# GpSimd's splits of x and of the early weights moved ahead of the add of the moved products; marks placed in two halves

### Which function is being tuned?

```python
# q, k, v: 2 x 8 x 768 x 64; proj: 64 x 6
q_bits = (einsum('bhsd,dk->bhsk', q, proj) > 0)      # k_bits alike; 6 bits make a bucket
mask = q_bucket[:, :, :, None] == k_bucket[:, :, None, :]
scores = where(mask, scale * q @ k.T, -1e9)
attn = softmax(scores)                                # denominator + 1e-9
x = attn @ v                                          # -> 1536 x 512 over all heads
h = x @ w_in                                          # 512 x 2048
x = (h * tanh(softplus(h))) @ w_out                   # 2048 x 512
h = x @ w_in2                                         # 512 x 1024
solu = h * softmax(h)
ln = (solu - mean) / sqrt(var + 1e-6) * g_ln
out = ln @ w_out2                                     # 1024 x 512
```

### What does the change do?

On GpSimd, the split of the early weights goes from after the add of the second head to before the add of the first head of the next turn; the split of x is parted from its scaling and goes to before the add of the second head. On the queue of SyncE, the load of the next weights goes from the end of a turn to the second head, behind the marks and the inverse row and ahead of v and the moved products. Each of the two DMAs of marks becomes two of half the columns, the first half sent at the end of the head before. Waits are added that keep the order.

```diff
@@ -185,7 +185,7 @@
 
             LOAD = 16
 
-            PLACED_HI, PLACED_LO, MARKED = 4 * 16, 2 * 16, 2 * 16
+            PLACED_HI, PLACED_LO, MARKED = 4 * 16, 2 * 16, 4 * 16
 
         NL = NF - NEARLY
         with ExitStack() as one:
@@ -439,13 +439,15 @@
                     for to in (k_hl[0:DH, s], k_hm[0:DH, s]):
                         sp.dma_start(to.bitcast(F32), qk_hi[DH:P].bitcast(F32)).then_inc(s_dh, 16)
 
-                def place_marks(i, s):
+                def place_marks(i, s, half):
                     if not exists(i, NHEAD):
                         return
-                    sp.wait_ge(s_mk, 2 * (i + 1))
+                    sp.wait_ge(s_mk, 2 * i + half + 1)
                     upto(s_sc, sp, QT * (i - 1))
-                    sp.dma_start(q_lm[DH:P, s].bitcast(F32), marks[0:DH].bitcast(F32)).then_inc(s_md, 16)
-                    sp.dma_start(k_hm[DH:P, s].bitcast(F32), marks[DH:P].bitcast(F32)).then_inc(s_md, 16)
+                    cols = slice(HALF * half, HALF * half + HALF)
+                    for to, rows in ((q_lm, slice(0, DH)), (k_hm, slice(DH, P))):
+                        sp.dma_start(to[DH:P, s, cols].bitcast(F32),
+                                     marks[rows, cols].bitcast(F32)).then_inc(s_md, 16)
 
                 def spread_inverse(i, h):
 
@@ -490,21 +492,23 @@
                         i = 2 * t + h
                         before = i - 1
                         pair = t if h else t - 1
-                        place_marks(i + 1, 1 - h)
+                        if i == 0:
+                            place_marks(i + 1, 1 - h, 0)
+                        place_marks(i + 1, 1 - h, 1)
                         if i == 0:
                             sp.dma_start(w_raw[:, 0, :], w1[0]).then_inc(wld[0], 16)
                             sp.dma_start(g_sb[:], g_ln).then_inc(c_g, 16)
                             sp.dma_start(w_raw[:, 1, :], w1[NEARLY + 1]).then_inc(wld[1], 16)
                         spread_inverse(before, 1 - h)
+                        if h == 1 and exists(t, NEARLY + 1) and t > 0:
+                            sp.wait_ge(s_el, t)
+                            sp.dma_start(w_raw[:, 0, :], w1[t]).then_inc(wld[0], 16)
                         load_v(i + 3, 1 - h)
                         move_pv(before, 1 - h)
                         spread_inverse_2(before, 1 - h, pair)
                         place(i + 2, h)
                         load_qk(i + 4, h)
-                    if exists(t, NEARLY):
-                        sp.wait_ge(s_el, t + 1)
-                        sp.dma_start(w_raw[:, 0, :], w1[t + 1] if isinstance(t, int) else w1[
-                            bass.ds(t + 1, 1)].rearrange("a p n -> (a p) n")).then_inc(wld[0], 16)
+                        place_marks(i + 2, h, 0)
                 for t in range(NPAIR):
                     body(t)
                 spread_inverse(NHEAD - 1, 1)
@@ -538,6 +542,8 @@
 
                     if not exists(i, NHEAD):
                         return
+                    if i % 2 == 0:
+                        upto(s_add, pool, i - 3)
 
                     pool.wait_ge(ldq[s], LOAD * (head + s))
                     pool.wait_ge(s_bits, i)
@@ -555,11 +561,16 @@
                     pool.wait_ge(s_lo, min(i + 4, NHEAD))
                     upto(s_vl, pool, min(i + 3, NHEAD))
                     upto(s_add, pool, i)
+
+                    if i % 2:
+                        upto(s_el, pool, min((i + 1) // 2, NEARLY))
+                    else:
+                        upto(s_xl, pool, i // 2)
                     pool.wait_ge(s_sh[h], LOAD * (i // 2 + 1))
                     pool.wait_ge(s_pe, GROUPS * (i + 1))
                     nc.gpsimd.tensor_tensor(x_f32[mine], pv_sb[mine, h], moved[mine], ALU.add).then_inc(s_add, 1)
 
-                def finish_x(t):
+                def scale_x(t):
 
                     if not exists(t, NPAIR):
                         return
@@ -568,6 +579,11 @@
                     x = x_f32[:].rearrange("p (j n) -> p j n", j=QT)
                     nc.gpsimd.tensor_tensor(x, x, inv_all[:].rearrange("p (n j) -> p j n", j=QT),
                                             ALU.mult).then_inc(s_xm, 1)
+
+                def split_x(t):
+
+                    if not exists(t, NPAIR):
+                        return
                     pool.wait_ge(s_xm, t + 1)
                     nc.gpsimd.tensor_copy(x_of(x_hi, t), x_f32[:]).then_inc(s_xh, 1)
                     pool.wait_ge(s_xh, t + 1)
@@ -578,7 +594,6 @@
 
                     if not exists(f, NEARLY):
                         return
-                    pool.wait_ge(s_add, 2 * f + 1)
                     pool.wait_ge(wld[0], 16 * (f + 1))
                     nc.gpsimd.tensor_copy(early(we_hi, f), w_raw[:, 0, :]).then_inc(s_eh, 1)
                     pool.wait_ge(s_eh, f + 1)
@@ -599,11 +614,14 @@
                         i = 2 * t + h
                         split_qk(i + 2, h, t + 1)
                         split_v(i + 1, 1 - h, t + h)
+
+                        if h == 0:
+                            early_split(t - 1)
+                        else:
+                            split_x(t - 1)
                         add_pv(i - 1, 1 - h)
                         if h == 0:
-                            finish_x(t - 1)
-                        else:
-                            early_split(t)
+                            scale_x(t - 1)
                 for t in range(NPAIR):
                     body(t)
```

### What did one profiled run look like?

One profiled execution on the slowest core, in us unless ns is written; L12 is line 12 of the kernel. 1 busy time (PEld: TensorE's weight loads), 2 busy tenths in 40 slices (PEclk: granted clock), 3 DMA queues, 4 the chain that ended last, 5 costly groups with the idle time before them and its releaser, 6 DMA issues.

```text
span 657.8 us, 10532 instructions
## 1 busy us (share of the span) xinstructions
PE 641.6 (98%) x3516; PEld 556.2 (85%) x3516; DVE 456.8 (69%) x855; ACT 363.0 (55%) x683; POOL 159.9 (24%) x138
## 2 busy tenths in 40 slices
PE   8989999999999999999999999999999999999998
PEld 6889989899999998888888888888888888888886
DVE  4869878888888885987556555576666565555553
ACT  5758877777777895665445444465555222222122
POOL 4256577656676750000000000000000000000000
PEclk9989999999999999999999999999999999999999
DMA  7768777686878611331000000011110000000001
GB/s 211 208 166 214 174 181 186 157 211 175 221 176 214 162 50 25 96 123 39 0 1 0 1 0 2 17 48 49 48 50 16 1 17 16 33 16 17 33 16 49
DMA packets 26324, 56.20 MB, mean 85 GB/s; under 512 B 6320, under 2 KB 8880, under 8 KB 26288
## 3 DMA queue, kind: packets, MB, share of 16 engines
q1 hardware_dynamic: 26000, 55.58, 31.9%
q10 hardware_dynamic: 288, 0.16, 0.1%
HBM read 25.40 MB, written 3.19 MB: 43 GB/s over the span
## 4 chain that ended last, share of the span: by engine, by line
PE 78%; POOL 9%; DMA 7%; SPq 2%; issue 2%; ACT 1%; DVE 1%; POOLq 0%; ACTq 0%
PE out L1247 10%; PE h L357 10%; PE acc L1100 7%; PE acc L1101 7%; PE acc L1102 7%; PE h L338 6%; PE h L339 6%; PE h L340 6%; PE pv_out L876 5%; PE probs_t L852 4%; DMA k_hl<-qk_lo 3%; DMA moved<-pv_sb 3%; PE scores L837 2%; PE scores L838 2%; POOL qk_lo L548 2%; POOL x_f L569 2%
## 5 line engine op out<-in xcount | busy, mean ns | idle before, releaser
L724 DVE TENSOR_SCALAR_CACHE_REDUCE junk<-scores 128x768 bf16<-128x768 f32 x96 | 91.5, 954 | 17.7 <-PE scores L838 16.4
L1130 POOL TENSOR_TENSOR st<-st 128x1 f32<-128x1 f32 x12 | 6.6, 549 | 392.7 <-DVE st L1189 392.7
L730 DVE TENSOR_TENSOR pt_lo<-probs_t,pt_hi 128x512 fp32r<-128x512 f32 x144 | 95.9, 685 | 7.6 <-ACT pt_hi L637 6.2
L637 ACT ACTIVATE pt_hi<-probs_t 128x512 fp32r<-128x512 f32 x144 | 80.8, 596 | 27.1 <-PE probs_t L852 26.0
L630 ACT ACTIVATE probs<-scores,nmax 128x768 f32<-128x768 f32 x96 | 86.4, 900 | 10.7 <-DVE junk L724 8.4
L977 ACT ACTIVATE u_sb<-h 128x512 f32<-128x512 f32 x48 | 28.7, 598 | 112.4 <-PE h L340 112.4
L852 PE MATMUL probs_t<-id_sb,probs 128*128 128x128 f32 x576 | 79.9, 274 | 1.4 <-DVE pt_lo L730 0.7
L876 PE MATMUL pv_out<-pt_hi,v_hl 128*128 128x256 f32 x288 | 79.5, 305 | 0.0
L852 PEld LDWEIGHTS probs_t<-id_sb,probs 128*128 128x128 f32 x576 | 68.1, 141 | 7.2 <-issue 1.5
L876 PE MATMUL pv_out<-pt_lo,v_hl 128*128 128x256 f32 x288 | 72.9, 282 | 0.0
L837 PE MATMUL scores<-k_hl,q_hh 128*128 128x384 f32 x192 | 65.8, 343 | 2.9 <-DMA k_hm<-marks 1.3
(11 more groups left out here) (128 smaller groups left out, 1506.3 us busy)
## 6 DMA issues: line engine op xcount, KB each, us to landing
w_raw<-in_w SPq DMA_DIRECT2D x16, 512.0 KB, 4.1
qk_raw<-in_qk_t SPq DMA_DIRECT2D x15, 384.0 KB, 4.8
q_hh<-qk_hi SPq DMA_DIRECT2D x30, 192.0 KB, 3.9
w_raw<-in_w SPq DMA_DIRECT2D x16, 256.0 KB, 2.6
v_raw<-in_v SPq DMA_DIRECT2D x16, 192.0 KB, 2.8
q_lm<-qk_lo SPq DMA_DIRECT2D x16, 192.0 KB, 4.5
k_hl<-qk_lo SPq DMA_DIRECT2D x16, 192.0 KB, 4.8
moved<-pv_sb SPq DMA_DIRECT2D x16, 192.0 KB, 3.0
```

Source lines behind the costliest of these rows:

```text
L637: nc.scalar.activation(blocks(pt_hi, jj, g), bankful(jj, g), ACT.Copy).then_inc(s_ph[b], 1)
L724: nc.vector.tensor_scalar(junk[:, j % 2], ps[j % 2][:, :, 0:HALF], -SCALE, None, ALU.mult, ALU.min, accum_out=nmax[:, j % 2:j % 2 + 1]).th ...
L730: nc.vector.tensor_tensor(blocks(pt_lo, jj, g), bankful(jj, g), blocks(pt_hi, jj, g), ALU.subtract).then_inc(s_pl[b], 1)
```

### How fast was the old version?

| what | value |
|---|---|
| time, median of 3 runs | 662.45 us (660.54 to 662.48) |
| time of the profiled execution | 659.61 us |
| its span in the profile | 657.8 us |
| granted TensorE clock, share of full speed | 0.997 |
| TensorE matmul busy | 641.6 us (98%) |
| VectorE busy | 456.8 us (69%) |
| ScalarE busy | 363.0 us (55%) |
| GpSimd busy | 159.9 us (24%) |

### What happened to the run time?

Faster: a run takes 1.0% less time than it did.

| what | before | after |
|---|---|---|
| median | 661.50 us (4 runs, 659.55 to 662.48) | 655.28 us (4 runs, 652.49 to 655.50) |
| ratio to before, 95% interval | | 0.990 (0.9862 to 0.9938) |
| profiled execution / its span | 659.61 / 657.8 us | 655.48 / 653.6 us |
| TensorE matmul busy | 641.6 us | 640.0 us |
| granted TensorE clock | 0.997 | 0.997 |

The account below looks back on a forecast made before the run. TensorE, busy for 98% of the span, was taken as the bound. The sum: 662.45 less 4.5 (hash waits) less perhaps 0.5 (marks) plus about 1 us (new ScalarE and VectorE waits) gives 658.5 us, range 655.0 to 662.3.

Parts of the forecast that it names:

- the ring: Attention stage: GpSimd's v split, SyncE's move of products, 4.10 us idle, add, x scaling and split, then next q and k split.
- the marks, put at 0.5 us: TensorE's products needing the marks: waits of 1.3 us in 3 waits, of which the sum took off perhaps 0.5 us.
- the 1 us of new waits: Whole kernel: about 1 us added for ScalarE and VectorE waits that come to light once TensorE runs ahead.
- The cap of 5.8 us on the gain: TensorE's attention-stage waits, 4.5 us for hash products and 1.3 us for marks, as all the change can give back.
- The hash waits: TensorE's hash products waiting for GpSimd's low part of q and k: 4.5 us in 7 waits, which should vanish.
- the 2.7 us that it would lose: GpSimd after the scaled x: the next q and k split comes about 2.7 us earlier.
- The weight split, said to gain nothing in the other head of the pair: Other head: GpSimd waited 0.67 us for the low parts' placement DMA, so no gain; TensorE did not wait there.
- The strongest way to slower: SyncE queue: 512 KB weight load delays the products' move 2 to 3 us; about 665 us; slower overall given 0.12.
- The halves: Marks placed in halves: two more DMA issues per head on a queue with room; may take most of 1.3 us.

### Why the kernel became faster, and by more than forecast

The forecast was 658.5 us, 4.0 us below the 662.45 us before, and faster with a chance of 0.62; measured were 655.28 us, 6.2 us below the 661.50 us taken beside it. The direction and the main mechanism, the ring, were right, and the gain was sized too small: counted from the 661.50 us beside it, the forecast leaves a fall of 3.0 us, and 6.2 us were measured. Two terms of the sum failed: the marks, put at 0.5 us, were worth 2.1 us, and the 1 us of new waits did not come. The cap of 5.8 us on the gain, read off the profile's wait rows, was too low as well: by distances between starts the same waits were 7.9 us.

**Main cause: the x split left a ring that paced the attention stage.** The ring is q and k split, v split, SyncE's queue, move of the products, add, scaling, x split, next q and k split. With the x split alone moved into the time of the move, a pair of heads went from 29.53 to 28.85 us and the time from 662.79 to 658.14 us (ratio 0.9932, 0.9905 to 0.9959). With the load of the weights sent behind the marks as well, the pair took 28.46 us and the time was 655.73 us, beside 661.46 us of the kernel before (ratio 0.9917). The whole change has 28.49 and 28.36 us a pair in two profiles. The weight split with its load, and the marks in halves, each alone, left the pair as it was (29.52 and 29.64 us), though each lowered the time by 0.4%. The three falls, 4.65, 2.8 and 2.5 us, add up to more than the whole change gave, so they can't simply be added.

**The hash waits (TensorE ahead of the hash, for GpSimd's low part of q and k), said to go for 4.5 us: the mechanism right, the size nearly.** They fell from 4.5 to 1.0 us in the waits of TensorE, and to 2.3 us in a second profile of the changed kernel. The forecast read off the ring and the 2.7 us that it would lose, and the q and k split behind the scaling indeed no longer waits for GpSimd's own work: after the scaling GpSimd has 1.86 us to spare. Such a wait costs a little more than its row says. The modelled duration of a matmul (0.27 us for a transpose) reaches past the start of the next one, which in an undisturbed row of six comes 0.11 us later. By distances between starts, the hash gaps after 60 us were 5.8 us before and 1.75 us after. The fall of about 4 us came near the 4.5 us partly by luck: the rows understate the loss, and not all of it went.

**The waits for marks ahead of the scores, said to give "perhaps 0.5" us: the step that failed most.** The profile itself had 1.3 us of waits for them; by distances between starts the gaps were 2.1 us, and all of them went. The forecast gave the credit to the halves. The cause was the queue: SyncE waited for the weight split before it sent the weight load (19.3 us in 7 waits in the kernel before), and the marks stood behind that wait. In the kernel with only the x split moved, SyncE stood 2.8 us there; with the load behind the marks they went out 3.6 us earlier, or 2.8 us earlier counted from the preceding hash product. In the steady heads it was that wait, not the 512 KB: right behind the load a placement of q's marks took 4.3 to 5.1 us from issue to landing, and at the same places with the load behind it 4.8 to 5.6 us. Only in the last pair, where most other loads have ended, it took 4.8 us behind the load and 2.7 us ahead of it. Nothing left SyncE between 164.24 and 167.00 us in the kernel with only the x split moved. The Trainium skill, "DMA: Bandwidth & Descriptors", section "Anatomy of one DMA — SWDGE (gpsimd) path", says that DMA engines do not wait on semaphores and that any such wait takes place on the issuing sequencer before dispatch. These rows, of SyncE's queue, agree.

**About 1 us of newly visible waits on ScalarE and VectorE: the second term that failed, they did not come.** TensorE's waits for them are the same in both profiles (0.7 us each for the transposes, 0.6 us ahead of the scores). Without this term, and with the marks at 2.1 us, the forecast's sum is 662.45 - 4.5 - 2.1 = 655.9 us. That this is so near the 655.28 us is in part chance. The two profiled executions, 659.61 and 655.48 us, are only 4.1 us apart: about 4 us of hash gaps and 2.1 us of marks, less 2.7 us by which the gap in head 1 (the hash product there, with no releaser in the profile) was longer, and 0.7 us that isn't traced. The forecast had no term for that gap.

**The weight split, said to gain nothing in the other head of the pair: right.** With it and its load moved, but x split as before, the pair stayed at 29.52 us; and with the weight split left in place, but x split and load moved, the pair was as short as with the whole change (28.46 us). With the weight split out of the way GpSimd waited 4.68 us there for the placement of the low parts instead, and the hash waits grew from 4.5 to 8.0 us while the marks' waits went. A wait that is taken away ahead of a point that something else paces comes back at that point. The 0.4% by which this kernel's median was lower is not explained.

**The strongest way to slower, the weight load delaying the move of the products: did not happen.** The load goes out 5.1 us before the move (153.69 and 158.76 us), and the move's landing took a median of 2.9 us after, 3.0 us before.

**The halves: no gain shown beside the rest.** Whole marks in the changed kernel gave 654.08 us, halves 655.28 and 654.75 us. Alone in the kernel before they took the waits for marks away too, but the hash then waited longer and the pair stayed at 29.64 us; the time was 0.4% lower, for which the runs show no cause.

### What carries over to other kernels?

When an engine with a 24% average busy share feeds the bottleneck, look for the ring it stands in, and move work from the stretch behind a transfer into the time of the transfer. Moving work off an engine pays only where that engine's own work ends last: here the 2.7 us of the x split, which stood on the ring, were worth 0.7 us a pair at once, and the 3.5 us of the weight split, in a place that a DMA covered anyway, left the pair as it was. In a queue that issues in program order, a transfer that must wait for a far event belongs behind all that the bottleneck needs soon; in the steady heads here the wait in front did the harm, not the bytes.

### What was not expected of the hardware?

Half the bytes did not land much sooner: a marks placement of 96 KB took 4.4 us from issue to landing (median after 60 us, kernel after) and one of 192 KB 4.8 us (kernel before), with DMA engines busy for 75 to 82% of the time from 60 to 210 us. The two figures come from kernels that differ in other things too. The first heads scatter most: the gap in head 1 was 2.98 and 5.42 us in two profiles of the same kernel, while the pair length later differed by 0.13 us (28.36 and 28.49 us).
